# One matmul per head on 64 rows of the array for the scores of a recurrent layer

### What is the reference?

```python
for t in range(S):
    m_new = np.maximum(f_gate[:, :, t] + m, i_gate[:, :, t])
    f_stab = np.exp(f_gate[:, :, t] + m - m_new)
    i_stab = np.exp(i_gate[:, :, t] - m_new)
    m = m_new
    C = f_stab[:, :, None, None] * C + i_stab[:, :, None, None] * np.einsum('bhd,bhe->bhde', vt, kt)
    n = f_stab[:, :, None] * n + i_stab[:, :, None] * kt
    h_tilde = np.einsum('bhde,bhe->bhd', C, qt)
    nq = np.einsum('bhd,bhd->bh', n, qt)[:, :, None]
    denom = np.maximum(np.abs(nq), 1.0)
    o = 1.0 / (1.0 + np.exp(-o_gate[:, :, t]))
    y[:, :, t] = o * h_tilde / denom
```

```python
x = _moe_ref(x=x, **moe_kwargs)             # out[mask] = np.maximum(x[mask] @ w1[e], 0.0) @ w2[e]
return _moe2_ref(x=x, **moe2_kwargs)        # h = x @ w_in; (max(h, 0) + alpha * min(h, 0)) @ w_out
```

### What was edited?

The padded copy `q_wide`, its loads and its memset go. Each head's scores are one matmul with its own 40 partitions of `k_in` and `q_in` (rows 0 to 39 or 64 to 103). The even heads of the pairs go to one PSUM bank and the odd ones to the other, so the order of heads in `LOGD`, `decay` and `probs` follows.

```diff
--- before.py
+++ after.py
@@ -200,7 +200,6 @@
         fade = ga("fade", [PD, NCH, B, HP])
         state = ga("state", [PD, B, HP, 2 * D1])
         q_in = ga("q_in", [PD, B, HP, P])
-        q_wide = ga("q_wide", [PD, B, HP, 2, P])
         k_in = ga("k_in", [PD, B, HP, P])
         k_row = ga("k_row", [P, B, HP, PD])
         sig = ga("sig", [P, NT, DM])
@@ -327,7 +326,7 @@
             for b in tail:
                 step(NCH, b)
 
-        LOADS = 9 * 16
+        LOADS = 7 * 16
 
         def nxt(c, b):
             return c + (b + 1) // B, (b + 1) % B
@@ -354,7 +353,6 @@
                 for half, at_row in enumerate((0, ODD)):
                     rows = slice(at_row, at_row + D)
                     sp.dma_start(q_in[rows, b, :, :], qT[c, b, half]).then_inc(tile_in[b], 16)
-                    sp.dma_start(q_wide[rows, b, :, half, :], qT[c, b, half]).then_inc(tile_in[b], 16)
                     sp.dma_start(k_in[rows, b, :, :], kT[c, b, half]).then_inc(tile_in[b], 16)
                     sp.dma_start(k_row[:, b, :, at_row:at_row + D], k[c, b, :, half]).then_inc(tile_in[b], 16)
                 sp.dma_start(v_in[:, b, :, 0:D], v[c, b]).then_inc(tile_in[b], 16)
@@ -399,7 +397,6 @@
             ch = Chain(pool, pool_step)
             pool.memset(v_in[:, :, :, D:D1], 1.0)
             pool.memset(q_in[:, :, :, :], 0.0)
-            pool.memset(q_wide[:, :, :, :, :], 0.0)
             pool.memset(k_in[:, :, :, :], 0.0)
             pool.memset(k_row[:, :, :, :], 0.0)
             pool.memset(fade[:, :, :, :], 1.0)
@@ -552,7 +549,7 @@
                     if not first(T, 1):
                         pe.wait_ge(decay_ready, 2 * T + half - 1)
                     for y in range(HP):
-                        h = H * b + HP * half + y
+                        h = H * b + 2 * y + half
                         ins = pe.matmul(LOGD[half][:, P * y:P * y + P], sel3[:, h:h + 1].to_broadcast([3 * HB, P]),
                                         peak3[:, bass.ts(c, P)], start=True, stop=True)
                     ins.then_inc(logd_ready, 1)
@@ -560,8 +557,10 @@
                     pe.wait_ge(probs_ready, 2 * T)
 
                 for y in range(HP):
-                    ins = pe.matmul(SCORE[y // 2][:, 2 * P * (y % 2):2 * P * (y % 2) + 2 * P], k_in[:, b, y, :],
-                                    q_wide[:, b, y, :, :].rearrange("p u t -> p (u t)"), start=True, stop=True)
+                    for half, at_row in enumerate((0, ODD)):
+                        rows = slice(at_row, at_row + D)
+                        ins = pe.matmul(SCORE[half][:, P * y:P * y + P], k_in[rows, b, y, :], q_in[rows, b, y, :],
+                                        start=True, stop=True)
                 ins.then_inc(scores_ready, 1)
 
             def prev(c, b, k):
@@ -594,7 +593,7 @@
                 for half in range(2):
                     pe.wait_ge(masked, 2 * T + half + 1)
                     for y in range(HP):
-                        h = HP * half + y
+                        h = 2 * y + half
                         ins = pe.matmul(YB[:, D1 * h:D1 * h + D1], probs[:, n, half, y, :], v_in[:, b, h, :], start=True, stop=True)
                 ins.then_inc(y_done, 1)
 
```

### Where does the old version spend its time?

How to read it: one execution, slowest core, us unless ns; L and a number is a source line. 1 busy time by engine, 2 the same in 40 slices (tenths; PEclk the granted TensorE clock), 3 DMA queues, 4 the chain that set the end, 5 groups by cost and what they waited for, 6 DMA issues and landing times.

```text
span 1029.6 us, 19885 instructions
## 1 busy us (share of the span) xinstructions
PE 897.7 (87%) x7118; PEld 773.9 (75%) x7118; DVE 672.3 (65%) x1649; ACT 298.7 (29%) x676; POOL 279.0 (27%) x260
## 2 busy tenths in 40 slices
PE   2999999521359999998999999999989999999996
PEld 2899999521248878887887888788878888888885
DVE  6666666478763886489468738955883786484353
ACT  6344334031111431242143113313411431342221
POOL 5434433054710232032223112320412232061001
PEclk9999999555569999999999999999999999999998
DMA  9665663253140022004100400310041003000000
GB/s 227 152 156 143 146 149 90 87 156 93 51 142 2 1 76 87 0 0 122 38 0 0 141 19 0 115 45 0 0 122 38 0 28 120 14 1 20 1 1 19
DMA packets 97777, 66.99 MB, mean 65 GB/s; under 512 B 64400, under 2 KB 88464, under 8 KB 97744
## 3 DMA queue, kind: packets, MB, share of 16 engines
q1 hardware_dynamic: 88816, 50.82, 18.8%
q0 software_dynamic: 2304, 7.87, 2.4%
q10 hardware_dynamic: 6624, 7.87, 2.3%
HBM read 58.67 MB, written 7.86 MB: 65 GB/s over the span
## 4 chain that ended last, share of the span: by engine, by line
PE 64%; DVE 27%; issue 6%; ACT 1%; DMA 1%; DVEq 0%; POOL 0%; SPq 0%
PE bank L689 13%; PE bank L691 10%; PE bank L690 10%; PE bank L636 5%; DVE above L1051 5%; DVE h_hi L1162 5%; PE bank L598 5%; PE bank L704 4%; PE bank L563 4%; DVE g_act L1159 3%; DVE h_lo L1164 3%; DVE by_row L1113 2%; PE bank L703 2%; PE bank L587 2%; PE bank L575 2%
## 5 line engine op out<-in xcount | busy, mean ns | idle before, releaser
L689 PE MATMUL bank<-wo_hi,h_hi 128*128 128x320 f32 x384 | 131.3, 342 | 19.2 <-DVE h_lo L1164 19.2
L872 ACT ACTIVATE g_act<-bank 128x384 f32<-128x384 f32 x128 | 62.9, 491 | 272.9 <-PE bank L704 272.9
L691 PE MATMUL bank<-wo_hi,h_lo 128*128 128x320 f32 x384 | 118.6, 309 | 0.0
L690 PE MATMUL bank<-wo_lo,h_hi 128*128 128x320 f32 x384 | 118.6, 309 | 0.0
L1159 DVE SCALAR_TENSOR_TENSOR g_act<-g_neg,neg_alpha,g_act 128x384 f32<-128x384 f32 x128 | 81.6, 638 | 55.2 <-ACT g_neg L873 53.0
L1154 DVE SCALAR_TENSOR_TENSOR h_lo<-bank,h_hi 128x384 fp32r<-128x384 f32 x64 | 35.7, 558 | 122.0 <-ACT h_hi L870 122.0
L636 PE MATMUL bank<-choice,above 128*15 128x8 bf16 (+1 forms) x1920 | 62.9, 167 | 48.8 <-DVE above L1051 39.1
L1164 DVE TENSOR_TENSOR h_lo<-g_act,h_hi 128x384 fp32r<-128x384 f32 x128 | 99.1, 774 | 4.4
L636 PEld LDWEIGHTS bank<-choice,above 128*15 128x15 bf16 (+1 forms) x1920 | 54.1, 91 | 63.6 <-DVE above L1051 44.2
L463 POOL TENSOR_TENSOR w_lo<-s,w_hi 128x1024 fp32r<-128x1024 f32 x16 | 39.6, 2478 | 217.2 <-ACT w_hi L848 217.2
L689 PEld LDWEIGHTS bank<-wo_hi,h_hi 128*128 128x128 f32 x384 | 72.0, 188 | 35.2 <-DVE h_lo L1164 26.2
(11 more groups left out here) (193 smaller groups left out, 1991.1 us busy)
## 6 DMA issues: line engine op xcount, KB each, us to landing
s<-w SPq DMA_DIRECT2D x8, 1280.0 KB, 9.4
s<-w SPq DMA_DIRECT2D x8, 1024.0 KB, 5.4
s<-w SPq DMA_DIRECT2D x24, 256.0 KB, 6.4
sig<-o ACTq DMA_DIRECT2D x6, 640.0 KB, 9.4
q_in<-qT SPq DMA_DIRECT2D x48, 80.0 KB
q_wide<-qT SPq DMA_DIRECT2D x48, 80.0 KB
k_in<-kT SPq DMA_DIRECT2D x48, 80.0 KB
k_row<-k SPq DMA_DIRECT2D x48, 80.0 KB
```

The source lines that it names most:

```text
L689: pe.matmul(acc, ah, bh, start=start, stop=False, skip_group_check=True)
L690: pe.matmul(acc, ah, bl, start=False, stop=False, skip_group_check=True)
L691: return pe.matmul(acc, al, bh, start=False, stop=stop, skip_group_check=True)
L872: act.activation(g_act[:, k % 3, :], up_bank(k)[:, 0:CAP], ACT.Relu)
```

### How fast was the old version?

| | |
|---|---|
| median of 3 runs | 1031.38 us (1030.86 to 1055.77) |
| the profiled execution's own time | 1031.4 us |
| its span | 1029.6 us |
| mean granted clock of TensorE | 0.939 |
| TensorE matmul, busy | 897.7 us (87%), 7118 instructions |
| TensorE weight load, busy | 773.9 us (75%) |
| VectorE, busy | 672.3 us (65%) |
| ScalarE, busy | 298.7 us (29%) |
| GpSimd, busy | 279.0 us (27%) |

### What was predicted before the run?

TensorE was taken to set the pace in the recurrent part's 24 tiles, with VectorE's norm capping the gain. About 2.5 us from the loop and 0.5 from the start gave 1031.4 - 3 = 1028.4 us, range 1022 to 1034.5 us.

### What happened to the run time?

Slower: a run takes 10.2% more time than it did.

The changed kernel is 10% slower: 1140.61 us (1138.86 to 1141.30, 10 runs) against 1042.81 us (1030.79 to 1056.53, 10 runs) for the kernel before, ratio 1.1019, 95% interval 1.0975 to 1.1063. The kernel before scatters between runs, so its median lies above that of its first three; the ratio leaves disturbed runs out. The profiled executions differ by the same amount: spans of 1029.6 and 1137.4 us, 107.8 us apart. Each changed matmul names 40 rows (0 to 39 or 64 to 103); the 64 rows of the title are not a number that any trace here shows.

A forecast was written before the change was run, and what follows sets the result against it.

The forecast's parts named there:

- the strongest way to the other side: Scores line L563 in the recurrent part: no overlap and 119 ns for each of the 16 records, 1034 us.
- the durations of the neighbouring lines: Recurrent tile: L598 already runs 16 records with 128-column weights in 1.91 us, 119 ns each; a tile takes 6.78 us.
- a possible gain of 1.8 us: First tiles, before VectorE limits anything: the scores block took 3.54 us, half of it is 1.8 us; 0.5 us counted.
- local sum: 24 recurrent tiles: shorter scores block, gain capped by the wait for norm; about 2.5 us from the loop.
- Partial overlap: Scores line L563, taken as likeliest: overlap on the array's two halves costs some 0.9 to 1.4 us, from 1.78 us.
- the wait for norm: L587 waits for VectorE's norm: even a scores block of no length brings only 0.16 us per tile, 4 us in all.
- the transfers and the memset: Loads and memset that the change removes: claimed not to be in the chain of waits.

### Why was the prediction wrong: the clock, not the sum?

**The main cause.** With its scores matmuls on 40 rows in place of 104, TensorE does not reach 2.4 GHz in the whole recurrent part. The kernel before reached 2.4 GHz at 26.5 us; the changed one first at 410.3 us, among the experts. Its tiles take 11.68 us in place of 6.78, although of TensorE's matmuls only the scores changed their form. What shows it is the kernel before with only its scores matmuls changed: they contract 40 rows in place of 104, with the same 8 records of 256 columns in the same order and all transfers kept (the odd heads' scores are left out, and the even heads' stand in their place). It took 1180.57 us in a single run, over 120 us more than any run of the kernel before, and its clock first rose at 452 us. The reverse holds as well: with the changed kernel's banks, order and 16 short records, but each matmul over all 104 rows, the time was 1041.56 us beside 1043.55 us for the kernel before (spans of 1030.4 and 1029.6 us in the profiled executions).

**The accounting.** The values of the first tile end at 33.18 us before and at 35.10 us after, 1.9 us later. The 22 tiles from there to the end of the last but one (181.28 and 289.77 us) take 148.1 us before and 254.7 after, 106.6 us more, or 4.9 us for each tile of 6.78 us that became one of 11.68 (the first ones lose a little less). Together that is 108.5 us. The last tile and the routing ran at the lower level in both kernels and lose nothing; the whole spans differ by 107.8 us.

**The step that failed.** The prediction forecast 1028.4 us (1022 to 1034.5) and put the strongest way to the other side, matmuls one after another at 119 ns a record, at 1034 us. It costed the new tile with the durations of the neighbouring lines as they stood, so it took for granted that the changed block has no part in the level that those lines run at. This term, put at nothing without a reason, measured 4.9 us for each tile of 6.78 us. Two signs lay in the profile before. The first scores block took 3.54 us and the same block later 1.78 us, so the level was reached only in the first tiles. And in the last tile, which has no scores block of a next tile ahead of it and waits for VectorE instead (TensorE busy for 1.62 of 3.00 us from 180 us on), the clock fell to 0.50 at 183.5 us, and the carried part took 2.00 us there in place of 0.85; this second sign does not tell the wait from the missing block. The prediction read the first of these as a possible gain of 1.8 us and did not ask what had ended it.

**What was right.** The prediction's local sum came out. Partial overlap was to bring the scores block to 0.9 to 1.4 us: at 2.4 GHz, in tiles of the changed kernel after a burst of full-row matmuls was put in, it took 1.16 us (1.95 in the same view before). The gain was to be held to 0.16 us a tile by the wait for norm: those tiles took 6.64 us, 0.14 less than 6.78, with TensorE waiting 0.28 us for norm. So even with the level kept the change would have been worth an estimated 24 x 0.14 = 3.4 us. At the start, the second scores block did come 1.5 us earlier. That the transfers and the memset bring nothing was not tested by itself, but the tiles bear it out at 1.2 GHz: the kernel with all of them kept and 40-row scores took 13.38 us a tile, 1.70 more than the changed kernel, and its longer scores block (3.71 against 2.01 us) is all of that.

**Rivals that fell.** *The overlap makes the block too short.* With all even heads first the 40-row block took 3.02 us in place of 2.01, and the kernel took 1166.54 us with the clock as low. *The block is shorter than before.* The kernel before with 40-row scores had a block of 3.71 us, against its old 3.54 at 1.2 GHz, and stayed low. *Zeros or data.* In the kernel before, for every head, more than half of the 104 streamed rows are zeros, and it reached the higher level; the 40-row kernels stream data alone and did not. *Twice as many and shorter matmuls, the two banks or the new order of heads.* With all of them and 104 rows a tile took 6.84 us, 0.06 more than before the change.

**A rival that did not fall.** *Only the rise is missing, and the changed loop would hold the level.* A burst of four 128-row matmuls ahead of the first tile raised the clock; it fell again at 34.7 us, and the kernel took 1145.28 us, but TensorE had waited for other engines before the fall. With such a burst in every fourth tile (1134.06 us) it fell four of five times 6.8 us after the rise with TensorE busy throughout, but at most 0.2 us of a 40-row block had run by then. The fifth time two whole tiles with 40-row blocks ran at 2.4 GHz, until the last tile's wait. So the 40-row loop does not reach the level by itself; whether it could hold it is not shown.

The Trainium skill, "TensorE: Matmul & The Clock Gate", Part 1, says that the level depends on how busy the engine has been recently. No busy time that the profile shows bears this out here: from 50 to 250 us TensorE is busy for 200.00 of 200.00 us in the changed kernel and stays at 1.2 GHz. The table of "Why this matters for your kernels" on that page advises small contractions on separate rows, as a single one takes the same time on few rows as on all. For the 8 records of 256 columns that was nearly so (3.72 us on 40 rows, 3.54 on 104, both in the first tile at 1.2 GHz). The 16 records of 128 columns took 3.09 us on 40 rows, even heads first, and 3.73 on 104 in the timeline of the first tile; one pair of neighbours can overlap there, so this does not settle it. The overlap that the table promises was there too; what it does not count is the clock of everything around.

**What stays open.** Whether it is the number of rows or the narrower tile of the array as such was not separated, nor how much of the loop could be narrowed before the level goes. Why the fifth burst held the level for 20.5 us and the others for 6.8 us is not settled either. The one difference seen ahead of it is that a 40-row block began 6.5 us after the rise, and 6.7 to 7.8 us after it in the others; the last chunk also has no loads of a next one (DMA share 0.07 in place of some 0.3).

### What carries over to other kernels?

Before a matmul is narrowed to the rows that hold data, ask what level of TensorE's clock the loop around it runs at, and whether the full-row matmuls that you would narrow are what brings it there: here zero padding that looked like waste (26% of the tile) was worth 10% of the kernel. After such a change, compare the duration of a matmul that was not touched, and not the clock column or the busy share. And where another engine's wait stands 0.16 us behind, the gain at stake is too small to risk the level for.

### What did the runs show of the hardware that was not expected?

- TensorE can be busy for 50.00 of 50.00 us, stretch after stretch, and stay at 1.2 GHz. It can also fall back to 1.2 GHz with no idle time ahead of the fall (at 80.8 us, behind a burst in every fourth tile).
- Padding counts: 104 rows, of which 40 hold data for each column, brought the higher level, 40 rows of data alone did not (1029.6 and 1178.8 us of span).
- The granted clock reads 1.0 until the level first changes. The changed kernel shows a mean of 0.997 and the one with a burst ahead of it 0.83, at nearly the same time (1140.61 and 1145.28 us) and with the same 3.56 us for the values of a tile: the burst raised the level for 6.8 us and made the records begin at 28 us.
- Pairs of 40-row matmuls on different halves of the array do overlap: 2.01 us for 16 records, against 3.02 us when neighbours share their rows, both at 1.2 GHz. The Trainium skill, "TensorE: Matmul & The Clock Gate", Part 3, says that matmuls in separate row groups run at the same time, and the trace agrees, with a factor of 1.5.
